# Scores of each attention unit issued directly ahead of the outputs of the unit before it, in the same PSUM banks, with the carried part of the outputs last and each buffer's load asked for when it is read

## The edit

The outputs of a unit get columns of their own in the two banks (328 on), beside the columns of scores and state shares (0 to 327). The scores of unit u + 1 then stand directly in front of the outputs of unit u, at the end of slots 2, 7 and 12, and no longer in slots 0, 5 and 10 between the two products. Of the outputs the part within the unit comes first and the carried part last, which then gives O_done. The state's share goes from slots 1, 6, 11 to 4, 9, 15, and the update of the state on VectorE from slots 2, 7, 12 to 0, 5, 10, so that more slots lie between the scores, the probabilities, the state and the outputs; the two halves of the gate's reciprocal and the exponentials get slots of their own. In the first block the slots are moved likewise, with a fourth unit's scores in it. On GpSimd the weights of a unit come in front of the masks and gate of the one before; both this stream and the loads are written out without loops. The loads of a unit are three, each asked for when its own buffer is read (S_done, O_done, x1_done), where all of it waited before for the unit's transposition (xT_done).

```diff
@@ -44,9 +44,15 @@
 DEEP = 6
 SKIPS = (4, 9)
 BUFS = 3
-SCORES, PROBS, OUTPUTS, READ, TURN = "scores", "probs", "outputs", "read", "turn"
-FIRST_SLOTS = {SCORES: (3, 7, 11), PROBS: (4, 8, 12), OUTPUTS: (5, 9, 13), READ: (6, 10, 14), TURN: (7, 11, 15)}
-UNIT_SLOTS = {SCORES: (0, 5, 10), PROBS: (1, 6, 11), OUTPUTS: (2, 7, 12), READ: (3, 8, 13), TURN: (4, 9, 14)}
+EXPS, RATES, SCORES, PROBS, GATE0, GATE1, STATE = "exps", "rates", "scores", "probs", "gate0", "gate1", "state"
+OUTPUTS, READ, TURN = "outputs", "read", "turn"
+FIRST_SLOTS = {EXPS: {3: 0, 6: 1, 9: 2, 12: 3}, SCORES: {3: 0, 7: 1, 10: 2, 13: 3}, RATES: {4: 0, 7: 1, 10: 2, 14: 3},
+               GATE0: {3: 0, 6: 1, 10: 2, 13: 3}, GATE1: {5: 0, 9: 1, 12: 2}, PROBS: {5: 0, 8: 1, 11: 2, 15: 3},
+               STATE: {6: 0, 9: 1, 12: 2}, OUTPUTS: {7: 0, 10: 1, 13: 2}, READ: {8: 0, 11: 1, 14: 2}, TURN: {9: 0, 12: 1, 15: 2}}
+UNIT_SLOTS = {EXPS: {1: 1, 6: 2, 11: 3}, SCORES: {2: 1, 7: 2, 12: 3}, RATES: {3: 1, 8: 2, 14: 3},
+              GATE0: {2: 1, 7: 2, 12: 3}, GATE1: {1: 0, 6: 1, 11: 2}, PROBS: {4: 1, 9: 2, 15: 3},
+              STATE: {0: 0, 5: 1, 10: 2}, OUTPUTS: {2: 0, 7: 1, 12: 2}, READ: {3: 0, 8: 1, 13: 2}, TURN: {4: 0, 9: 1, 14: 2}}
+TURNS = tuple(UNIT_SLOTS[TURN])
 TURN2 = (5, 10, 15)
 PIECES = 8
 RAW_IN, RAW_OUT = 2, 2
@@ -247,6 +253,7 @@
             return unit(b, c) - TILES + 1
 
         ROWS = PACK * HD
+        OUT = GROUPS * PACK * VD
 
         def group_cols(g):
             return slice(PACK * VD * g, PACK * VD * (g + 1))
@@ -298,7 +305,8 @@
                 slots = (UNIT_SLOTS if n else FIRST_SLOTS)[step]
                 if n >= BLOCKS - 1 or i % FT not in slots:
                     return None
-                return (n + 1) // HALVES, (n + 1) % HALVES * TILES + slots.index(i % FT)
+                u = (n + 1) * TILES + slots[i % FT]
+                return divmod(u, CHUNKS) if u < BATCH * CHUNKS else None
 
             def starts(self, n, i):
 
@@ -412,11 +420,24 @@
                     n = len(range(i, HEADS, PACK))
                     sp.dma_start(eG_b[HD * i:HD * (i + 1), p, 0:n, :], x.to_broadcast([HD, n, CHUNK])).then_inc(done, 16)
 
-            def load_unit(b, c):
-
-                wait_count(xT_done, unit(b, c) - BUFS + 1)
-                load_unit_inputs(b, c)
-                load_unit_decays(b, c)
+            def load_scores(u):
+
+                if u < BATCH * CHUNKS:
+                    wait_count(S_done, u - BUFS + 1)
+                    load_qk(*divmod(u, CHUNKS))
+
+            def load_carried(u):
+
+                if u < BATCH * CHUNKS:
+                    wait_count(O_done, u - BUFS + 1)
+                    load_unit_decays(*divmod(u, CHUNKS))
+                    load_q3(*divmod(u, CHUNKS))
+
+            def load_values(u):
+
+                if u < BATCH * CHUNKS:
+                    wait_count(x1_done, u - BUFS + 1)
+                    load_kvo(*divmod(u, CHUNKS))
 
             def load_raw_in(w, k):
 
@@ -483,33 +504,37 @@
             sp.wait_ge(e_stored, 16)
             load_unit_decays(0, 3)
             load_raw_out(w1o, 2)
+            load_unit_decays(0, 4)
             wait_count(x1_done, 3)
             load_q3(0, 5)
             load_kvo(0, 5)
-            load_unit_decays(0, 4)
             load_raw_out(w1o, 3)
+            load_unit_decays(0, 5)
             load_raw_in(w1i, 4)
-            load_unit_decays(0, 5)
+            load_raw_in(w1i, 5)
+            load_scores(6)
             load_raw_out(w1o, 4)
-            load_raw_in(w1i, 5)
+            load_raw_in(w1i, 6)
+            load_carried(6)
+            load_scores(7)
+            load_raw_in(w1i, 7)
             load_raw_out(w1o, 5)
-            load_raw_in(w1i, 6)
+            load_values(6)
+            load_carried(7)
+            load_scores(8)
             load_raw_out(w1o, 6)
-            load_raw_in(w1i, 7)
-            load_unit(1, 0)
+            load_values(7)
             load_raw_out(w1o, 7)
-            load_unit(1, 1)
-            load_unit(1, 2)
-            with sp.Fori(0, BATCH - 2) as b:
-                for c in range(TILES, CHUNKS):
-                    load_unit(b + 1, c)
-                store_x2(b * 2)
-                for c in range(TILES):
-                    load_unit(b + 2, c)
-                store_x2(b * 2 + 1)
-            for c in range(TILES, CHUNKS):
-                load_unit(BATCH - 1, c)
-            store_x2(BLOCKS - 4)
+            load_carried(8)
+            load_scores(9)
+            load_values(8)
+            for n in range(BLOCKS - 2):
+                for u in range((n + 3) * TILES, (n + 4) * TILES):
+                    load_carried(u)
+                    load_scores(u + 1)
+                    load_values(u)
+                if n < BLOCKS - 3:
+                    store_x2(n)
             for k in range(RAW_IN):
                 load_raw_in(w2i, PIECES + k)
             for k in range(RAW_OUT):
@@ -579,8 +604,10 @@
                 if first(b, c) and c == 2:
                     pe.wait_ge(eG_done, 2)
                     pe.wait_ge(dx_done, 2)
-                if not first(b, c):
-                    pe.wait_ge(x1_done, unit(b, c))
+                if unit(b, c) == TILES:
+                    pe.wait_ge(xT_done, TILES)
+                elif not first(b, c):
+                    pe.wait_ge(F_done, ended(*divmod(unit(b, c) - 1, CHUNKS)))
                 for i in range(2):
                     for u in range(SUBS):
                         for e in range(2):
@@ -596,6 +623,7 @@
                     pe.wait_ge(ph_done, c + 1)
                 else:
                     pe.wait_ge(P_done, late(b, c))
+                    pe.wait_ge(x1_done, unit(b, c))
                 pe.wait_ge(kvo_in[c % BUFS], unit_loaded(b, c))
                 if isinstance(b, int) and unit(b, c) == 0:
                     pe.wait_ge(kw0_done, 1)
@@ -614,15 +642,16 @@
             def unit_carried(b, c):
 
                 pe.wait_ge(qe_done, unit(b, c) + 1)
-                pe.wait_ge(F_done, ended(b, c))
                 pe.wait_ge(C_done, middle(b, c))
                 for g in range(GROUPS):
                     for u in range(SUBS):
                         if c == 0 and u == 0:
                             continue
                         state = Cm[0:ROWS, (c - 1) % 2, 1, :] if u == 0 else Cm[0:ROWS, c % 2, 0, :]
-                        nc.tensor.matmul(unit_banks(b, c)[g // 2][side(u), group_cols(g % 2)], qe[0:ROWS, c % BUFS, g, side(u)],
-                                         state[:, group_cols(g)], start=(g % 2 == 0), stop=False, skip_group_check=True)
+                        last = nc.tensor.matmul(unit_banks(b, c)[g // 2][side(u), OUT:OUT + 2 * PACK * VD][:, group_cols(g % 2)],
+                                                qe[0:ROWS, c % BUFS, g, side(u)], state[:, group_cols(g)], start=False, stop=True,
+                                                skip_group_check=True)
+                last.then_inc(O_done, 1)
 
             def unit_within(b, c):
 
@@ -630,13 +659,13 @@
                     pe.wait_ge(ph_done, c + 1)
                 else:
                     pe.wait_ge(P_done, late(b, c))
+                pe.wait_ge(F_done, ended(b, c))
                 for h in range(SIDE):
                     for u in range(SUBS):
                         for e in range(2):
-                            last = nc.tensor.matmul(unit_banks(b, c)[e][side(u), VD * h:VD * (h + 1)], D[side(e), c % BUFS, h, side(u)],
-                                                    v_s[side(e), c % BUFS, u, h, :], start=(c == 0 and u == 0 and h == 0),
-                                                    stop=(h == SIDE - 1), skip_group_check=True)
-                last.then_inc(O_done, 1)
+                            nc.tensor.matmul(unit_banks(b, c)[e][side(u), OUT + VD * h:OUT + VD * (h + 1)], D[side(e), c % BUFS, h, side(u)],
+                                             v_s[side(e), c % BUFS, u, h, :], start=(h == 0), stop=(c == 0 and u == 0),
+                                             skip_group_check=True)
 
             def transposes(bank, x, done):
 
@@ -713,11 +742,9 @@
                     first_product(ring_bank[i % 4], xT[:, row.half(i)], j)
                 if (u := row.unit(i, TURN)) and j < FT - 1:
                     unit_transpose(*u)
-                if u := row.unit(i, SCORES):
-                    unit_scores(*u)
                 t = row.turn2(i)
                 if t is not None:
-                    if row.unit(i - i % FT + UNIT_SLOTS[TURN][t], TURN):
+                    if row.unit(i - i % FT + TURNS[t], TURN):
 
                         pe.wait_ge(xT_done, row.block(i) * TILES + TILES + t + 1)
                     block_transpose(row.block(i) - 1, t)
@@ -736,9 +763,11 @@
                     second_product(row, o)
                 if u := row.unit(i, PROBS):
                     unit_state(*u)
+                if u := row.unit(i, SCORES):
+                    unit_scores(*u)
```

(70 more changed lines are left out.)

## The program it belongs to

```python
# attention, for each step t
m_new = maximum(f[t] + m, i[t])
f_stab, i_stab, m = exp(f[t] + m - m_new), exp(i[t] - m_new), m_new
C = f_stab * C + i_stab * outer(v[t], k[t])
n = f_stab * n + i_stab * k[t]
y[t] = sigmoid(o_gate[t]) * (C @ q[t]) / maximum(abs(n . q[t]), 1.0)
# x: y as 3072 tokens x 320
h = x @ w_in          # 320 -> 2048
x = maximum(0.01 * h, h) @ w_out
h = x @ w2_in
out = (h * cos(h)) @ w2_out
```

## The kernel as it stood

| | us |
|---|---|
| median of 3 runs | 832.18 |
| lowest, highest | 830.66, 832.70 |
| the profiled execution's own time | 829.89 |
| its span in the trace | 828.1 |
| TensorE matmul busy | 813.1 (98%) |
| VectorE busy | 635.2 (77%) |
| ScalarE busy | 466.1 (56%) |
| GpSimd busy | 341.2 (41%) |

### Profiler output for the unedited kernel

The page is one execution under the profiler, slowest core; times in us unless marked ns, Lnnn a source line. Parts: engine busy times, 40 slices in busy tenths (PEclk is TensorE's granted clock), DMA queues, the critical chain, the costliest instruction groups (busy, mean ns, idle before and its releaser), DMA issues.

```text
span 828.1 us, 18281 instructions
## 1 busy us (share of the span) xinstructions
PE 813.1 (98%) x6961; PEld 783.2 (95%) x6961; DVE 635.2 (77%) x1377; ACT 466.1 (56%) x1034; POOL 341.2 (41%) x350
## 2 busy tenths in 40 slices
PE   8889999999999999999999999999999999999998
PEld 6788899999999999999999999999999999999998
DVE  8699667776777766777744588888888888888896
ACT  5354433433433334334346687777777767677776
POOL 5777434333333343333316643333333333333332
PEclk9999999999999999999999999999999999999999
DMA  9555523424433224244023410302020202020000
GB/s 291 168 164 156 166 79 79 127 82 133 133 95 127 79 79 127 79 130 147 1 97 109 137 62 1 120 2 72 1 72 1 73 1 72 1 68 5 1 25 25
DMA packets 36952, 70.10 MB, mean 85 GB/s; under 512 B 3524, under 2 KB 24068, under 8 KB 36868
## 3 DMA queue, kind: packets, MB, share of 16 engines
q1 hardware_dynamic: 36820, 68.91, 26.9%
q10 hardware_dynamic: 48, 0.05, 0.0%
HBM read 56.95 MB, written 11.99 MB: 83 GB/s over the span
## 4 chain that ended last, share of the span: by engine, by line
PE 88%; DVE 7%; ACT 2%; issue 2%; POOL 1%; DVEq 0%; POOLq 0%; ACTq 0%
PE h L666 31%; PE acc L679 12%; PE acc L681 12%; PE acc L680 12%; PE s L666 10%; PE x L644 2%; PE s L624 2%; PE s L608 2%; PE s L636 2%; DVE r_f L1250 2%; PE s L589 2%; DVE g_lo L1225 1%; DVE r_f L1248 1%; DVE g_f L1258 0%; ACT t_f L838 0%
## 5 line engine op out<-in xcount | busy, mean ns | idle before, releaser
L666 PE MATMUL h<-xT,w_in 128*128 128x384 f32 x1536 | 304.9, 340 | 0.5 <-DVE xT L1217 0.5
L666 PEld LDWEIGHTS h<-xT,w_in 128*128 128x128 f32 x1536 | 265.3, 188 | 3.5 <-DVE xT L1217 0.6
L838 ACT ACTIVATE t_f<-h 128x384 f32<-128x384 f32 x192 | 94.3, 491 | 285.3 <-PE h L666 284.1
L679 PE MATMUL acc<-w_out,g_hi 128*128 128x320 f32 x756 | 237.9, 315 | 0.7 <-POOL g_lo L1562 0.4
L681 PE MATMUL acc<-w_out,g_lo 128*128 128x320 f32 x756 | 233.6, 309 | 0.0
L680 PE MATMUL acc<-w_out,g_hi 128*128 128x320 f32 x756 | 232.2, 307 | 0.0
L1562 POOL TENSOR_TENSOR g_lo<-g_f,g_hi 128x384 fp32r<-128x384 f32 x123 | 126.0, 1024 | 203.8 <-ACT g_hi L838 203.8
L1238 DVE TENSOR_TENSOR g_f<-h,t_f 128x384 f32<-128x384 f32 x128 | 71.2, 556 | 104.4 <-ACT t_f L838 104.3
L679 PEld LDWEIGHTS acc<-w_out,g_hi 128*128 128x128 f32 x756 | 142.0, 188 | 2.6 <-issue 1.1
L680 PEld LDWEIGHTS acc<-w_out,g_hi 128*128 128x128 f32 x756 | 142.1, 188 | 0.0
L681 PEld LDWEIGHTS acc<-w_out,g_lo 128*128 128x128 f32 x756 | 141.8, 188 | 0.0
(11 more groups left out here) (163 smaller groups left out, 817.3 us busy)
## 6 DMA issues: line engine op xcount, KB each, us to landing
qk_s<-qk SPq DMA_DIRECT2D x24, 512.0 KB, 3.9
kvo_s<-kvo SPq DMA_DIRECT2D x24, 484.0 KB, 5.2
x_dram<-stage SPq DMA_DIRECT2D x8, 960.0 KB, 5.9
xT<-x_dram SPq DMA_DIRECT2D x8, 960.0 KB, 4.9
D<-g_dram SPq DMA_DIRECT2D x42, 128.0 KB
qe<-q SPq DMA_DIRECT2D x24, 160.0 KB, 5.4
out<-x SPq DMA_DIRECT2D x24, 160.0 KB, 1.8
eG_b<-e_dram SPq DMA_DIRECT2D x42, 80.0 KB
```

Of the source, the lines that this page charges most:

```text
L666: last = nc.tensor.matmul(bank[:, 0:BLOCK], w(a), x[:, k, :], start=(n == 0), stop=(n == 7))
L679: nc.tensor.matmul(acc[t][:, 0:DM], hi[:, r], w_out[:, 0, j, :], start=(j == 0), stop=False)
L838: copy = lambda o, i, **k: nc.scalar.activation(o, i, ACT.Copy, **k)
```

## Expected

The prediction took TensorE to bound the kernel once the first block is over. It summed 832.2 - 4.2 (returns) - 1.9 (first block) = 826 and took 826.5 us, with a range of 821 to 831.5.

## On the chip

New time over old: 0.9951, so close to no change.

| | before | after |
|---|---|---|
| median, us | 830.83 (5 runs) | 826.75 (5 runs) |
| lowest, highest | 830.45, 832.70 | 825.49, 828.48 |
| span of the profiled execution | 828.1 | 823.7 |

The ratio of the times is 0.9951, with a 95% interval from 0.9939 to 0.9963: 4.1 us less.

What follows compares the result with a forecast made beforehand.

Steps and rivals of the forecast that it cites:

- TensorE bounds the kernel behind the first block, and only its own time counts: After the first block: TensorE busy 49.81 us of 50, so shorter waits of other engines are worth nothing.
- One return from small to large matmuls saved for each unit, 0.20 us: Scores directly before outputs: the first large matmul behind them no longer takes 0.35 us against 0.15, saving 0.20 us per unit.
- The small matmuls keep their length: Scores and outputs on TensorE: the small matmuls themselves should take as long as before; no saving counted.
- 4.2 us from 21 units: Scores moved in front of outputs: 0.20 us saved for each of 21 units, 4.2 us in all.
- 2 us gained in the first block: First block, 60 us: half of TensorE's 3.8 us idle time in one half of it counted as gained, 2 us.
- The mechanism that was named: First block: TensorE's waits for probabilities (2.6 us) and masked state (1.2 us) both get at least one slot more.
- The way to the slower side, pieces of w_out that come late: First block: three or four w_out pieces 2 to 3 us late stall large products, 836 us; slower had 0.12.

## Afterwards

### Why the time was right and two of its steps were not

The main cause of the gain: the scores of a unit now stand directly ahead of the outputs of the unit before. With the scores alone put back between the two large products, in the 17 units of blocks 1 to 6 that have them, the kernel took 832.7 us, where the changed one takes 826.75 us and the one before 830.8 us; the six blocks became 5.96 us longer, 0.35 us a unit. The rest of the change, without this, is 0.2% slower than the kernel before.

The forecast was 826.5 us, 5.7 us below a median of 832.2 us. Measured were 826.75 us, but only 4.1 us below a kernel before that came out at 830.8 us. That the two times meet within 0.3 us is luck: the gain was 1.6 us smaller than forecast, and the starting point was 1.35 us lower.

Step by step, as the prediction put it:

- **TensorE bounds the kernel behind the first block, and only its own time counts: right.** It is busy 49.99 us of 50 after as it was 49.81 before. With the longer distances between scores, state and outputs kept and the scores put apart again, the kernel was 0.2% slower than before, so these distances brought nothing.
- **One return from small to large matmuls saved for each unit, 0.20 us: right in size, though incomplete.** The first large matmul behind the scores took 0.35 us where its neighbours take 0.15, and with scores and outputs adjacent but the carried part first, 0.19 us a unit was saved against scores standing apart. Before the change two of three scores had a block's transposition behind them, which took 0.48 us there and 0.33 us behind large matmuls, so that the return cost 0.15 us in these units; the prediction did not count this.
- **The small matmuls keep their length: wrong.** The prediction said so without a row for it and put the term at zero; it is 0.16 us a unit. The part within the unit takes 0.45 us directly behind the scores and 0.61 us behind the carried part or behind large matmuls; with only these two parts swapped, the six blocks became 2.68 us longer and the kernel took 830.3 us. Scores (40 rows by 64 columns of the array) and the part within (64 by 64) both stand in pieces of 64 rows by 64 columns, while the carried part has 80 rows. The Trainium skill, in TensorEngine Tiling (Array Packing), section Key Properties, says that "Changing tiling mode (not just tile) drains the TensorE". The rows agree in kind: a group behind another in pieces of the same size is 0.16 us shorter, and the return to the full array costs 0.20 us.
- **4.2 us from 21 units: too small.** The 18 units of blocks 1 to 6 alone gave 5.6 us, 7.0 us by the trace less 1.35 us of work of unit 6 that moved into block 0.
- **2 us gained in the first block: wrong in sign.** The block became 2.7 us longer, 1.3 us without the moved work. The mechanism that was named did act: the wait for the probabilities fell from 2.6 to 0.4 us, that for the masked state went, and at the ninth product (62.27 us before, 59.52 us after, from starts at 34.93 and 34.85 us) the stream was 2.7 us ahead of before. Then it lost more than that. The state's share of a unit now waits for the reading of the outputs of the unit before it, in the same banks, and in the first block both stand in one slot. VectorE comes late there, behind 2.03 us of w_in's split, and idles another 0.83 us for the gate. TensorE stood 2.33 us at slot 8 and 1.60 us at slot 11, and its granted clock was 0.76 in the 7 us around the first of these waits, with the lower level of 1.2 GHz in part of them. In all TensorE idled 5.7 us in this block and not 4.8, and the lower clock cost 1.3 us, estimated from the same stretch at the higher level: 5.2 us from the state's share to the next product but one, against 3.9 us. With VectorE's order alone changed, so that it fills that idle time, the profiled execution kept its clock at 1.00 and its first block took 1.5 us less. Over four executions the median is 825.8 us, 0.9 us less than that of the change and within the noise; three of these executions have a mean clock just below 1.00, so it is not shown that this order keeps the clock up. The prediction read the diff for waits that become longer apart, and not for the wait that it adds.
- **The way to the slower side, pieces of w_out that come late: real, but small.** One piece, not three or four, came late, by 1.4 us. Its split put ahead made that wait 1.0 us shorter and the time 826.9 us, no different; what it costs in the end is open.

So the sum was made of terms that missed on both sides: blocks 1 to 6 brought 5.6 us where 4.2 us were expected of all units, and the first block cost 1.3 us instead of bringing 2. Together that is 4.3 us and not 6.1.

On the added wait: the outputs have columns of their own, so no data hang on it. The Trainium skill, in PSUM — Partial Sum Buffer, section PSUM bank collisions raise a hardware error, says that accesses of two engines to one bank in the same 32 partitions collide even at different columns. By that rule the wait has to stand; no run here takes it away.

### What to carry to other kernels

Where TensorE is the bound and alternates between small packed matmuls and large ones, count the borders between them and the shapes on both sides: put small groups side by side, those of one shape next to each other. In a diff that moves buffers apart within a bank, look for the waits that the shared bank still needs, and ask in the least even stage (here the first block, with the weights' splits on VectorE) whether producer and consumer now stand in one slot. Around a stall of 2.33 us TensorE's clock fell here, at a cost of 1.3 us beside the stall itself, so the trace of such a stage is read with its granted clock.

### What was not expected of the hardware

The same 32 matmuls of 64x64 pieces took 0.45 us behind 32 others in such pieces, and 0.61 us behind the 80-row ones or behind full ones. And TensorE's granted clock fell around an idle time of 2.33 us within a well-filled stretch, in the changed kernel and in two variants with the same first block (0.76 to 0.77 in the 7 us around), and around one of 3.32 us in a third (0.76 from 67 to 74 us). It stayed at 1.00 through idle times of 1.84 and 1.93 us in another kernel at the same places. That is one execution, and what else decides the fall is open. The fall cost 1.3 us, against 2.33 us of the wait itself.
